# Mixture of experts after attention: the first expert's columns gathered by TensorE products, and its output product placed ahead of the second unit

### What does this kernel compute?

```python
# attention: B, H, S, D = 2, 8, 768, 64; keys count only where a 6-bit hash of key and query agrees
mask = q_bucket[:, :, :, None] == k_bucket[:, :, None, :]
scores = np.where(mask, scale * np.matmul(q, k.transpose(0, 1, 3, 2)), -1000000000.0)
attn_out = softmax(scores) @ v
x = attn_out.transpose(0, 2, 1, 3).reshape(1536, 512)

# mixture of experts: N, D, E, F = 1536, 512, 8, 1024; each token goes to its best expert
expert_idx = np.argmax(x @ w_gate, axis=1)
for e in range(E):
    h = np.maximum(x[expert_idx == e] @ w1[e], 0.0)
    out[expert_idx == e] = gate_w[expert_idx == e, None] * (h @ w2[e])

# gated layer: d_ff = 1536
xn = out / rms(out) * rms_g
g, val = xn @ w_gate2, xn @ w_val
result = (g * sigmoid(g) * val) @ w_out
```

### Which lines change?

The window becomes two buffers, one for even and one for odd units. A row of column numbers is added to the constants. For unit 0, VectorE compares each token's sorted position with the 512 column numbers, which gives a 0/1 matrix for each tile of 128 tokens; TensorE multiplies the token rows (high parts, then low parts) by these matrices, 96 products in all, and ScalarE copies the eight results from PSUM to the even window. So unit 0 no longer reads `xT`. The unit widths of the eight experts go into the table in an early operation of their own. The low part of weight item 0 is made in halves, one by GpSimd ahead of the scatters and one by VectorE behind the hit matrices. The order on TensorE becomes hidden 0, output 0, hidden 1, hidden 2, output 1 and so on, and the weight items change places to match. The read of gates and token numbers (`gi`) moves behind the expert weight loads, and two memsets move ahead of the last head's normalization.

```diff
@@ -49,7 +49,9 @@
 GWORDS = 2 * KD * GC
-STAGE_AT = [3, 4, 5]
+STAGE_AT = [1, 3, 5]
+EARLY_WIDTHS = 5
+START_AT = 5
 SPLIT_AT = [2, 5]
@@ -74,7 +76,7 @@
 def constants():
-    c = np.zeros((P, C_W), np.float32)
+    c = np.zeros((P, C_W + WMAX), np.float32)
     p = np.arange(P)
@@ -88,6 +90,7 @@
             c[:, C_TOK + b * T + t] = b * SEQ + t * P + p
+    c[:, C_W:C_W + WMAX] = np.arange(WMAX)
     return c
@@ -135,11 +138,11 @@
 def item_of_hidden(u):
-    return 0 if u == 0 else 2 * u - 1
+    return 2 * u if u < 2 else 2 * u - 1
...
 def item_of_output(u):
-    return 2 * BLOCKS - 1 if u == BLOCKS - 1 else 2 * u + 2
+    return 1 if u == 0 else 2 * BLOCKS - 1 if u == BLOCKS - 1 else 2 * u + 2
@@ -207,18 +210,23 @@
         ring += [sb(f"ring{i}", [P, ITEM], F32, at) for i in range(2, RING)]
+        low_at = at[0]
         low = [sb(f"low{i}", [P, ITEM], BF16, at) for i in range(RING)]
...
         window_at = at[0]
-        window = sb("window", [P, 2, KD, WMAX], BF16, at)
+        odd_window = sb("odd_window", [P, 2, KD, WMAX], BF16, at)
         hT_at = at[0]
         hT = [sb(f"hT{i}", [P, 2, KF, WMAX], BF16, at) for i in range(2)]
+        window = [sb("even_window", [P, 2, KD, WMAX], BF16, [at[0]]), odd_window]
         inv_at = sb("inv_at", [P, ROUNDS, GROUP], F32, at)
...
-        at = [hT_at]
+        columns = sb("columns", [P, WMAX], F32, [window_at])
+        one_hot = sb("one_hot", [P, TT, WMAX], BF16, [low_at + 2 * ITEM * 2])
+        assert TT * WMAX <= 2 * ITEM
+        at = [hT_at + 2 * KF * WMAX * 2]
         L2 = sb("L2", [P, TT, E], F32, at)
...
@@ -462,7 +476,7 @@
             sp.dma_start(router[:, :, :], w_router.rearrange("(j p) e -> p j e", p=P)).then_inc(router_in, 16)
-            sp.dma_start(cst[:, :], consts).then_inc(cst_in, 16)
+            sp.dma_start(cst[:, :], consts[:, 0:C_W]).then_inc(cst_in, 16)
             load_words(0)
@@ -493,15 +507,17 @@
             load_hidden(0, 0)
-            load_hidden(1, 1)
+            load_output(0, 0)
...
                 sp.wait_ge(score_in[h % BUFS], 48 * (h // BUFS + 1))
-            load_output(0, 0)
+            load_hidden(1, 1)
             sp.wait_ge(u_ready, NH - 2)
             load_hidden(2, 2)
+            sp.wait_ge(u_ready, NH - 1)
+            sp.dma_start(columns[:, :], consts[:, C_W:C_W + WMAX]).then_inc(ruler_in, 16)
@@ -509,9 +525,6 @@
                     .then_inc(columns_in[c], 16)
-            sp.dma_start(gi[:, :, :], xs.rearrange("(t p) c -> p t c", p=P)[:, :, DM:DM + 2],
-                         allow_slow_non_contiguous=True).then_inc(gate_in, 16)
             sp.wait_ge(table_ready, 1)
@@ -524,12 +537,14 @@
                         load_output(u, u)
+            sp.dma_start(gi[:, :, :], xs.rearrange("(t p) c -> p t c", p=P)[:, :, DM:DM + 2],
+                         allow_slow_non_contiguous=True).then_inc(gate_in, 16)
             for n in range(WGROUPS):
...
-                    sp.wait_ge(staged[(BLOCKS - 1) % 2], (BLOCKS - 1) // 2 + len(STAGE_AT))
+                    sp.wait_ge(staged[(BLOCKS - 1) % 2], BLOCKS // 2)
                     sp.dma_start(wo[:, :, :], w_out.rearrange("(j p) n -> p j n", p=P)).then_inc(wo_loaded, 16)
@@ -688,20 +703,46 @@
-            pe.wait_ge(table_ready, 1)
             widths = [pe.shape_register(u) for u in range(BLOCKS)]
-            for u in range(BLOCKS):
+            def take_width(u):
                 n = pe.value_load(table[0:1, T_COUNT + u:T_COUNT + u + 1], min_val=1, max_val=WMAX)
                 pe.move_shape([widths[u]], [[(1, n)]])
+            pe.wait_ge(width_ready, 1)
+            for u in range(EARLY_WIDTHS):
+                take_width(u)
+            def gather(m, t):
+                o = bank(m).shape_from_register(widths[0])
+                hit = one_hot[:, t, :].shape_from_register(widths[0])
+                return mm(o, out_parts[:, t, m * P:(m + 1) * P], hit, start=(t == 0), stop=(t == TT - 1))
+            pe.wait_ge(row_hi_ready, NH)
+            pe.wait_ge(row_lo_ready, NH)
+            for t in range(TT):
+                pe.wait_ge(one_hot_ready, t + 1)
+                for m in range(KD):
+                    last = gather(m, t)
+                    if t == TT - 1:
+                        last.then_inc(gathered, 1)
+            for m in range(KD, 2 * KD):
+                for t in range(TT):
+                    last = gather(m, t)
+                last.then_inc(gathered, 1)
+            take_width(EARLY_WIDTHS)
...
                     if u:
-                        pe.wait_ge(staged[u % 2], u // 2 + (len(STAGE_AT) if u % 2 else 0))
+                        pe.wait_ge(staged[u % 2], (u + 1) // 2)
+                        pe.wait_ge(w_split, k)
                     else:
-                        pe.wait_ge(columns_in[0], 16)
-                    pe.wait_ge(w_split, k + 1)
+                        pe.wait_ge(first_columns, 2 * KD)
+                        pe.wait_ge(first_split, 2)
                 if m >= 4:
@@ -709,7 +750,7 @@
                     w_hi, w_lo = upper[k % RING][:, c:c + P, 1], low[k % RING][:, c:c + P]
-                    x_hi, x_lo = ((window if u else xT_parts)[:, a, j, 0:WMAX] for a in range(2))
+                    x_hi, x_lo = (window[u % 2][:, a, j, :] for a in range(2))
                     xh, xl = x_hi.shape_from_register(widths[u]), x_lo.shape_from_register(widths[u])
@@ -737,7 +778,15 @@
                 hidden(0, f)
-            for u in range(1, BLOCKS):
+            for u in range(EARLY_WIDTHS + 1, E):
+                take_width(u)
+            outputs(0)
+            pe.wait_ge(table_ready, 1)
+            for f in range(KF):
+                hidden(1, f)
+            for u in range(2, BLOCKS):
+                if u >= E:
+                    take_width(u)
                 for f in range(KF):
@@ -766,7 +815,7 @@
                 if c == 0 and f % GF == 0:
-                    pe.wait_ge(w_split, 2 * BLOCKS + g + 1)
+                    pe.wait_ge(w_split, 2 * BLOCKS + g)
                 if n >= 2:
@@ -889,27 +938,30 @@
-            act.wait_ge(table_ready, 1)
-            starts = [act.value_load(table[0:1, T_START + u:T_START + u + 1], min_val=0, max_val=NTOK)
-                      for u in range(BLOCKS)]
+            starts = {0: 0}
+            def take_start(u):
+                starts[u] = act.value_load(table[0:1, T_START + u:T_START + u + 1], min_val=0, max_val=NTOK)
...
-                for c in range(2 if u == 1 else ROUNDS):
-                    act.wait_ge(columns_in[c], 16)
-                if u > 1:
-                    act.wait_ge(h_ready, KF * u)
-                columns = xT[:, bass.ds(starts[u], 2 * KD * NTOK - NTOK + WMAX)]
+                lo, hi = planes.start, planes.stop
+                if lo == 0:
+                    for c in range(2 if u == 1 else ROUNDS):
+                        act.wait_ge(columns_in[c], 16)
+                    if u > 1:
+                        act.wait_ge(h_ready, KF * (u - 1))
+                rows = xT[:, bass.ds(starts[u], 2 * KD * NTOK - NTOK + WMAX)]
                 part = 2 * KD - 1
-                lo, hi = planes.start, min(planes.stop, part)
-                last = copy(window[:, :, :, :].rearrange("p a j c -> p (a j) c")[:, lo:hi, :],
-                            columns[:, lo * NTOK:hi * NTOK].rearrange("p (m c) -> p m c", c=NTOK)[:, :, 0:WMAX])
-                if planes.stop > part:
-                    last = copy(window[:, 1, KD - 1, :], columns[:, part * NTOK:part * NTOK + WMAX])
-                last.then_inc(staged[u % 2], 1)
-            def take_output_block(u):
-                for c in range(KD):
+                to = window[u % 2][:, :, :, :].rearrange("p a j c -> p (a j) c")
+                last = copy(to[:, lo:min(hi, part), :],
+                            rows[:, lo * NTOK:min(hi, part) * NTOK].rearrange("p (m c) -> p m c", c=NTOK)[:, :, 0:WMAX])
+                if hi > part:
+                    last = copy(to[:, part, :], rows[:, part * NTOK:part * NTOK + WMAX])
+                    last.then_inc(staged[u % 2], 1)
+            def take_output_block(u, blocks=range(KD)):
+                for c in blocks:
                     act.wait_ge(y_ready, KD * u + c + 1)
@@ -920,15 +972,29 @@
+            for m in range(2 * KD):
+                act.wait_ge(gathered, m + 1)
+                copy(window[0][:, m // KD, m % KD, :], bank(m)).then_inc(first_columns, 1)
             for f in range(KF):
                 take_hidden(0, f)
+                if f == START_AT:
+                    act.wait_ge(table_ready, 1)
+                    take_start(1)
+            act.wait_ge(scattered, 16 * TT)
+            take_output_block(0, range(0, 1))
+            stage(1, slice(0, 2 * KD))
+            take_output_block(0, range(1, KD))
+            take_start(2)
+            for f in range(KF):
+                take_hidden(1, f)
                 if f in STAGE_AT:
                     i = STAGE_AT.index(f)
```

(45 more changed lines are left out.)

### Where does the old version spend its time?

The page is one execution under the profiler, slowest core; times in us unless marked ns, Lnnn a source line. Parts: engine busy times, 40 slices in busy tenths (PEclk is TensorE's granted clock), DMA queues, the critical chain, the costliest instruction groups (busy, mean ns, idle before and its releaser), DMA issues.

```text
span 719.5 us, 14747 instructions
## 1 busy us (share of the span) xinstructions
PE 642.2 (89%) x6238; PEld 416.1 (58%) x6274; DVE 364.3 (51%) x644; ACT 292.8 (41%) x498; POOL 406.2 (56%) x246
## 2 busy tenths in 40 slices
PE   3799999999997019999999889999999999999997
PEld 1256666666675029999998874444444444444442
DVE  6878888988973805444556545232222223222321
ACT  1355655655654007675667744231121111121112
POOL 5377777877876499798979954652222111131112
PEclk9999999999999559999999679999999999999999
DMA  6986495584494277777778890000000000010001
GB/s 175 236 210 125 129 217 112 144 206 103 107 341 182 100 193 180 257 288 243 264 245 303 304 374 8 1 0 1 1 21 38 1 0 1 1 58 1 1 0 59
DMA packets 59282, 94.11 MB, mean 131 GB/s; under 512 B 30192, under 2 KB 34416, under 8 KB 58192
## 3 DMA queue, kind: packets, MB, share of 16 engines
q1 hardware_dynamic: 57296, 86.86, 41.2%
q0 software_dynamic: 1920, 6.31, 2.3%
HBM read 76.72 MB, written 6.30 MB: 115 GB/s over the span
## 4 chain that ended last, share of the span: by engine, by line
PE 76%; DVE 13%; DMA 3%; issue 3%; ACT 2%; POOL 2%; SPq 1%; POOLq 0%; DVEq 0%; ACTq 0%
PE psum L778 9%; PE psum L779 9%; PE psum L777 9%; PE psum L787 4%; PE psum L788 4%; PE psum L789 4%; PE psum L576 3%; PE psum L733 3%; PE psum L735 3%; PE psum L734 3%; PE psum L714 3%; PE psum L715 3%; PE psum L716 3%; PE psum L590 3%; DVE psum L1050 3%
## 5 line engine op out<-in xcount | busy, mean ns | idle before, releaser
L1376 POOL TENSOR_TENSOR s_lo<-sv,s_hi 128x512 bf16<-128x512 f32 x36 | 41.5, 1153 | 197.4 <-ACT s_hi L833 197.1
L1301 POOL TENSOR_TENSOR probs_lo<-probs 128x768 bf16<-128x768 f32 x80 | 118.5, 1490 | 60.0 <-ACT probs L871 59.7
L1330 POOL TENSOR_TENSOR low<-ring 128x4096 bf16<-128x4096 f32 x20 | 139.9, 7013 | 15.6 <-DMA ring<-in_moe_w 15.6
L871 ACT ACTIVATE probs<-psum 128x384 f32<-128x384 f32 x192 | 92.4, 489 | 72.0 <-PE psum L591 69.3
L778 PE MATMUL psum<-y,ring 128*128 128x512 bf16 x284 | 107.6, 379 | 0.4
L779 PE MATMUL psum<-y,low 128*128 128x512 bf16 x282 | 106.9, 379 | 0.2
L777 PE MATMUL psum<-y,ring 128*128 128x512 bf16 x280 | 106.1, 379 | 0.3
L1258 DVE TENSOR_TENSOR gp<-psum,inv_at 128x512 f32<-128x512 f32 x36 | 24.9, 691 | 150.1 <-PE psum L779 146.3
L1050 DVE TENSOR_REDUCE psum<-psum 128x1 f32<-128x768 f32 x96 | 88.5, 960 | 15.2 <-PE psum L576 14.5
L966 ACT ACTIVATE sig<-gp 128x512 f32<-128x512 f32 x36 | 22.7, 630 | 138.1 <-DVE gp L1258 138.1
L1214 DVE SCALAR_TENSOR_TENSOR hT<-psum,hT 128x512 bf16<-128x512 f32 x80 | 53.9, 689 | 38.6 <-ACT hT L890 37.4
(11 more groups left out here) (194 smaller groups left out, 1456.3 us busy)
## 6 DMA issues: line engine op xcount, KB each, us to landing
ring<-in_moe_w SPq DMA_DIRECT2D x20, 2048.0 KB, 8.6
pair_in<-in_qk SPq DMA_DIRECT2D x8, 1152.0 KB, 5.8
head<-in_qk SPq DMA_DIRECT2D x16, 384.0 KB
head<-in_qk SPq DMA_DIRECT2D x32, 192.0 KB, 5.4
head<-pair_in SPq DMA_DIRECT2D x32, 192.0 KB, 3.6
value<-in_v SPq DMA_DIRECT2D x16, 192.0 KB, 5.9
ring<-in_moe_w_gate SPq DMA_DIRECT2D x4, 768.0 KB, 9.5
ring<-in_moe_w_val SPq DMA_DIRECT2D x4, 768.0 KB, 11.0
```

Source lines behind the costliest of these rows:

```text
L871: nc.scalar.activation(probs[h % 2][:, t, half * HALF:(half + 1) * HALF], bank(ST_BANK + n % 2)[:, 0:HALF], ACT.Exp, scale=SCALE).then_inc ...
L1301: G.tensor_tensor(probs_lo[par][:, t, :], probs[par][:, t, :], probs_up[par][:, t, :], ALU.subtract)\
L1330: G.tensor_tensor(low[k % RING][:, :], ring[k % RING][:, :], upper[k % RING][:, :, 1], ALU.subtract)\
```

### How fast was the old version?

| | |
|---|---|
| median of 3 runs | 720.84 us (719.41 to 721.77) |
| profiled execution, its own time | 721.32 us |
| its span | 719.5 us |
| TensorE matmul | 642.2 us busy (89%) |
| GpSimd | 406.2 us busy (56%) |
| VectorE | 364.3 us busy (51%) |
| ScalarE | 292.8 us busy (41%) |
| VectorE op on 128x512 f32 (L1214, `hT`, x80) | 689 ns mean |
| GpSimd split of one weight item (L1330, 128x4096, x20) | 7013 ns mean |
| weight item, 2 MB, from issue to landing (x20) | 8.6 us median |

### What happened to the run time?

Change in run time: -0.64%.

The changed kernel takes 716.8 us (median of 5 runs, 716.11 to 717.32), the kernel before beside it 720.93 us (5 runs, 719.41 to 722.58). The ratio is 0.9936 with a 95% interval of 0.9918 to 0.9954: faster by 4.1 us, where 11 us were forecast, and 1.8 us above the forecast range of 706.5 to 715. The profiled execution took 717.1 us, its span is 715.3 us.

A forecast was written before the change was run, and what follows sets the result against it. Bound: TensorE idle until unit 0, then saturated. Unit 1 near 274 with output 0 done, against 285.9 before, gives 12 us; minus 1 us for slowed scatters, nearly all reaching the end: 710 us, range 706.5 to 715.

The forecast's parts named there:

- the source of the gain: TensorE's idle stretch before unit 0: about 96 extra products placed there let unit 0 start before 266.24; worth 12 us.
- the forecast had 274: Unit 1's start on TensorE: second transpose lands at 270.7, about 3 us of copies follow; 277.78 before the change.
- unit 0 starts between 252 and 258: TensorE's first expert product: hits marked near 249.5, then 48 low products in 4 us, 8 at half clock; 266.24 before.
- my bound: VectorE's hit marking before unit 0: twelve 128x512 operations at 689 ns each, an upper estimate, ending near 249.5.
- output 0 waits for its split: Unit 0's output product: waits for the next weight split, 257.1 to 264.1 (7.0 us), and ends near 273.
- 1 us for slower scatters: GpSimd's scatters, slowed by VectorE working beside them: 1 us taken off the 12 us gain.
- the wait for the second transpose: Before unit 1: second transpose lands at 266.2 + 4.5 = 270.7, then about 3 us of copies.
- Splits and weight loads kept ahead: After unit 1's start: splits of 7.0 us against passes of 8.1, so nearly all the gain reaches the end.
- the strongest case against: Expert weights requested just behind the transposes, splits fall behind TensorE, gain given back: 724 us; slower had chance 0.03.

### Why was the prediction right in direction and wrong in size?

The forecast was 710 us, 706.5 to 715; the kernel takes 716.8 us, 4.1 us less than before instead of 11. The direction and the source of the gain were right; one step of the sum failed, and smaller terms were too small.

**Main cause of what was measured.** The gain comes from the gather, because unit 0 no longer waits for the transposes: it starts at 262.59 us of the span and not at 266.24. With the gather taken out and the rest of the change kept, the kernel took 723.5 us (ratio to before 1.0028), with it 716.8 us. So, on top of the new order, the gather is worth 6.7 us, and the rest (order, second window, half split on VectorE) costs about 2 us by itself; the gather in the old order was not run. The gain stops at 4 us because the twelve indirect scatters of GpSimd, in flight at the same time, hold up TensorE: ScalarE stood idle 5.84 us for the seventh of the eight gather results and 2.29 us for the eighth. From unit 0's start on, TensorE had one wait of 1.5 us up to unit 1's first product at 281.68, where the forecast had 274.

**The step that failed: "unit 0 starts between 252 and 258".** I counted the gather as hit matrices plus 48 products at their rate, and took TensorE to be undisturbed. The hit matrices took less than my bound (4.86 us for twelve, where I had 8.3), but the first 48 products did not keep up with them at half clock (granted 0.50 until 248 us); the last ones ran at full clock, and all 96 were over at 254.17 by their records, within what I had assumed. Yet unit 0 started at 262.59. With the scatters held back until the gather was done it started at 252.91, and then hidden 0, now beside the scatters, was held instead: its groups came up to 5.0 us apart where 1.0 us is usual. Reading the gather's stationary operand from another tile changed nothing (716.5 us), nor did moving a register read that stood behind the products (716.11 us, one run). With twelve plain stores of the same rows from the same queue in place of the indirect ones the hold vanished (unit 0 at 254.46), though the DMAs moved 312 GB/s beside the gather and not 160. So the indirect scatters hold it, and not the amount of traffic. Whether it is their indirect form or the scattered order of the rows in DRAM was not separated, and what inside the chip they share with TensorE was not found.

**What the hold costs.** With plain stores, and splits and transposes made to start where they do in the changed kernel, unit 0 started at 252.87 and the kernel took 712.7 us: 4.1 us less than the changed kernel. That would have lain within the range. Of the 9.7 us by which unit 0 starts sooner there (7.7 of them the hold), only 4 to 5 reach the end, since behind it output 0 waits for its split (it starts at 266.93) and unit 1 for its columns (277.95), as the forecast had it. In the changed kernel neither wait bound: the split was done at 267.4 and output 0 started at 273.76; the window was full at 280.19 and unit 1 started at 281.68.

**The terms that were too small: 1 us for slower scatters, and the wait for the second transpose.** From the first scatter to the first split it is 17.08 us where it was 15.06, so 2.0 us. The mechanism was the one named: the issues beside VectorE's hit matrices take 1.2 to 1.3 us, and the one beside its half split 2.29 us, where 0.96 us is usual. Splits and transposes start that much later. With the hit matrices gone and the half split left it was 16.25, and with the scatters behind the hit matrices 15.06. I had also put the second transpose's landing 11.2 us behind the start of the transposes (6.7 and 4.5) and the copies of unit 1's columns at 3 us; in the run without the hold just named they took 12.3 and 3.7 us, so that unit 1 started at 277.95 even there. With plain stores, which are issued in 7.55 us, and the splits behind VectorE's table, the whole kernel took 707.93 us, 8.9 us less. That is more than the price of hold and slowed scatters: its transposes start at 255.65, 3.8 us sooner than in the kernel before the change, too. These rows are not in expert order, so it is a price and not a kernel to use.

**What held.** After the start nothing was given back: hidden 9 was done at 408.61 us before and at 404.55 after, 4.06 us sooner, and the end came 4.2 us sooner by the spans. Splits and weight loads kept ahead, so the strongest case against (weights asked for late, 724 us) did not come: from 282 to 405 us TensorE waited for neither. The output product of unit 0 did run in time in which unit 1's columns were still on their way.

**A collision that the changed kernel just avoids.** In the run with plain stores alone (730.32 us) GpSimd's splits began at 250.25, while VectorE still computed its table; one 128x8 operation then took 22.17 us, until three splits were over. The Trainium skill, page "GPSIMD Engine Reference", section "Specifications", says that GpSimd's SBUF interfaces are shared with VectorE, and that they contend with VectorE instructions in a 2-port mode or with two SBUF inputs. The trace agrees: the operation has two SBUF inputs, and it ended with the third split (271.24 and 271.20). VectorE's 128x512 operation on `hT`, one of whose inputs lies in PSUM, took 0.69 us beside splits. An operation on 128x8 with one input took 6.76 us beside a split when the stores were on SyncE's queue; whether it ran in a 2-port mode no trace shows. In the changed kernel the table is done at 257.55, and the splits begin at 260.41.

### What carries over to other kernels?

Before work is moved into an idle stretch of an engine, look at what else is in flight there: an idle stretch in the profile shows that the engine has no work, not that work put there would run at its usual rate. When a consumer starts late and the profile names nobody, compare the records of the products with the records of their completion signals, and test by shifting the suspected traffic: the delay followed the scatters. And where GpSimd's long operations follow right behind small VectorE operations, whatever speeds GpSimd up can make VectorE wait for the full length of an operation.

### What was not expected of the hardware?

While twelve indirect scatters of GpSimd were in flight, completion signals of TensorE came up to 10.95 us after the modelled end of their product (259.33 to 270.28, with the scatters beside hidden 0), the last ones of eight 0.12 us apart at the end of the scatters, and gaps of up to 1.3 us stood between products that waited for nothing. In the changed kernel the hold set in late: the first scatter was issued at 243.33, ScalarE's first copies followed each other from 250.00 on, and the first long wait came at 253.17; TensorE was at half clock (granted 0.50) until 248. Plain stores of the same bytes from GpSimd's queue did not do this, and neither did those from SyncE's, which lay beside only the first half of the gather. Four indirect stores of results (532 to 537 us in the changed kernel) did not do it either; there TensorE stays busy for 8.00 us of 8 with products of 512 columns, 39 in that time, where the gather has about 12 a microsecond. Whether the rate of the products makes the difference stays open: it was not tried. All this is from profiled executions.

One 128x8 VectorE operation took 22.17 us beside three GpSimd operations of 7 us, and even a single-input one (L1272, 128x8) took 6.76 us beside one.
